# Expert weights split while the dense batches run, and the hidden rows turned by VectorE

## The diff under test

- From chunk 8 on, one "unit" of the expert weights (128 x 512, 256 KB) is split in each of 128 chunks: loaded, its hi part made by ScalarE and its lo part by GpSimd, and hi and lo together (512 KB) stored to `w_split` in DRAM. In the expert part the split weights of an expert (8.4 MB, twice the raw bytes) are read straight into a slot of `W`, in 512 KB pieces; VectorE splits none.
- In tiles 2 to 35 VectorE turns the hidden rows (`turn_he`, 16 transposes of 32 x 256 for a tile) in place of TensorE. Tiles 0, 1 and from 36 on still use TensorE. ScalarE and GpSimd split the turned rows in two halves; ScalarE's copy of the raw turned rows falls away in tiles 2 to 35.
- The rows of x2 are turned into the half of `A` that the running batch doesn't use, not into `xr`; so `xr` is free, and the x columns of batch t+2 are asked for at the start of batch t+1 and not after its rows are stored.

The diff, cut to its core:

```diff
-    ECHUNKS = 2 * ECH
-    RING = 4
     EW = 4 * K * FE
+    UNIT = 512
+    UNITS = 2 * K * FE // UNIT
+    SLOTS = 4
+    SPLIT_FROM = 8
+    NQ = E * UNITS
+    LAYER_16 = 16 * UNITS // 2
+    HALF = P // 2
...
+    w_split = nc.dram_tensor("w_split", [E, P, EW], F32).ap()
...
-            spare = dense.enter_context(nc.sbuf_tensor("spare", [P, 4 * CH], F32R))
+            units = dense.enter_context(nc.sbuf_tensor("units", [P, SLOTS, 2 * UNIT], F32R))
...
-        x2_rows = xr[:].rearrange("p (t m) -> p t m", m=P)
+        x2_rows = [Araw[:, 2048 * i:2048 * (i + 1)].rearrange("p (t m) -> p t m", m=P) for i in range(2)]
...
-        raw = [xn[:, 0:1024], xn[:, 1024:2048], sp1[:], xr[:, 0:1024]]
+        unit = [units[:, i, :].bitcast(F32) for i in range(SLOTS)]
+        unit_lo = [units[:, i, 0:UNIT] for i in range(SLOTS)]
+        unit_hi = [units[:, i, UNIT:2 * UNIT] for i in range(SLOTS)]
+        unit_raw = [units[:, i, 0:UNIT].bitcast(F32) for i in range(SLOTS)]
+        W1 = [W[:, EW * i:EW * i + EW // 2].bitcast(F32) for i in range(2)]
+        W2 = [W[:, EW * i + EW // 2:EW * (i + 1)].bitcast(F32) for i in range(2)]
...
+        def raw_unit(q):
+            e, i = q // UNITS, q % UNITS
+            return w_experts[e, i // 2 * P:(i // 2 + 1) * P, UNIT * (i % 2):UNIT * (i % 2 + 1)]
+
+        def split_unit(e, n):
+            return w_split[ds(e, 1), :, 2 * UNIT * n:2 * UNIT * (n + 1)].rearrange("o p n -> (o p) n")
...
-            for t in range(1, B):
-                if t + 1 < B:
+            def store_unit(q):
+                sp.wait_ge(unit_lo_made, q + 1)
+                sp.dma_start(w_split[q // UNITS, :, 2 * UNIT * (q % UNITS):2 * UNIT * (q % UNITS + 1)], unit[q % SLOTS]
+                             ).then_inc(unit_stored[q % SLOTS], 16)
+
+            def load_unit(q):
+                if q >= SLOTS:
+                    sp.wait_ge(unit_stored[q % SLOTS], 16 * (q // SLOTS))
+                sp.dma_start(unit_raw[q % SLOTS], raw_unit(q)).then_inc(unit_loaded[q % SLOTS], 16)
+
+            for c in range(SPLIT_FROM - 2, FC * B + FC // 2 + 1):
+                t, f = c // FC, c % FC
+                if 0 <= c - SPLIT_FROM - 1 < NQ:
+                    store_unit(c - SPLIT_FROM - 1)
+                if 0 <= c - SPLIT_FROM + 2 < NQ:
+                    load_unit(c - SPLIT_FROM + 2)
+                if 1 <= t and f == 0 and t + 1 < B:
                     sp.wait_ge(G_done, NB * t)
                     load_state(t + 1)
-                store_rows(t - 1)
-                if t + 1 < B:
-                    sp.wait_ge(x2_stored, ROWS_16 * t)
+                    sp.wait_ge(A_lo_made, t + 1)
                     load_xT(t + 1)
+                if 1 <= t and f == 6:
+                    store_rows(t - 1)
+                if 1 <= t and f == 7 and t + 1 < B:
                     sp.wait_ge(sums_done, t + 1)
                     load_x(t + 1)
...
+            def load_W1(e, i):
+                for n in range(UNITS // 2):
+                    sp.dma_start(W1[i][:, 2 * UNIT * n:2 * UNIT * (n + 1)], split_unit(e, n)).then_inc(w1_loaded[i], 16)
+
+            def load_W2(e, i):
+                for n in range(UNITS // 2):
+                    sp.dma_start(W2[i][:, 2 * UNIT * n:2 * UNIT * (n + 1)], split_unit(e, UNITS // 2 + n)
+                                 ).then_inc(w2_loaded[i], 16)
+
+            for i in range(SLOTS):
+                sp.wait_ge(unit_stored[i], 16 * (NQ // SLOTS))
             e = expert_at(0)
-            for i in range(RING - 1):
-                sp.dma_start(raw[i], expert_chunk_at(e, i)).then_inc(raw_loaded[i], 16)
-            store_rows(B - 1)
-            sp.wait_ge(x2_stored, ROWS_16 * B)
-            sp.dma_start(raw[RING - 1], expert_chunk_at(e, RING - 1)).then_inc(raw_loaded[RING - 1], 16)
-            for c in range(RING, ECH + RING):
-                sp.wait_ge(chunks_split, c - RING + 1)
-                sp.dma_start(raw[c % RING], expert_chunk_at(e, c)).then_inc(raw_loaded[c % RING], 16)
+            sp.wait_ge(h_done, FC * B)
+            load_W1(e, 0)
+            sp.wait_ge(h_done, FC * (B + 1))
+            load_W2(e, 0)
...
-            with sp.Fori(2, E) as p:
+            sp.wait_ge(g_used, FC * (B + 1))
+            load_W1(e, 1)
+            load_W2(e, 1)
+            sp.wait_ge(tables_ready, 1)
+            for p in range(2, E):
+                i = p % 2
                 e = expert_at(p)
-                for i in range(ECHUNKS):
-                    sp.wait_ge(chunks_split, p * ECHUNKS + (i - RING + 1))
-                    sp.dma_start(raw[i % RING], expert_chunk_at(e, i)).then_inc(raw_loaded[i % RING], 16)
+
+                end = sp.value_load(ends_i[0:1, p - 2:p - 1], min_val=0, max_val=CAPT)
+                sp.wait_ge(w1_loaded[i], LAYER_16 * (p // 2 + i))
+                sp.wait_ge(he_done, end + 1)
+                load_W1(e, i)
+                sp.wait_ge(w2_loaded[i], LAYER_16 * (p // 2 + i))
+                sp.wait_ge(tile_done, end + 1)
+                load_W2(e, i)
...
+            def he_lo_of(j, turned_by_PE=None):
+                if turned_by_PE is not None:
+                    pool.wait_ge(he_raw_copied, turned_by_PE)
+                for i in range(2):
+                    cols = slice(HALF * i, HALF * (i + 1))
+                    pool.wait_ge(he_hi_made, j * 2 + (i + 1))
+                    nc.gpsimd.tensor_tensor(he_lo[:, :, cols], h_raw[:, :, cols], he_hi[:, :, cols],
+                                            ALU.subtract).then_inc(he_lo_made, 1)
+
+            def unit_lo_of(q):
+                pool.wait_ge(unit_hi_made, q + 1)
+                nc.gpsimd.tensor_tensor(unit_lo[q % SLOTS], unit_raw[q % SLOTS], unit_hi[q % SLOTS],
+                                        ALU.subtract).then_inc(unit_lo_made, 1)
...
+                if 0 <= c - SPLIT_FROM < NQ:
+                    unit_lo_of(c - SPLIT_FROM)
...
             def make_A_hi(b):
                 act.wait_ge(a_back_made, b)
+                if b > 1:
+                    act.wait_ge(x2_stored, ROWS_16 * (b - 1))
...
-            def expert0_hi(chunks):
-                for i in chunks:
-                    act.wait_ge(raw_loaded[i % RING], 16 * (i // RING + 1))
-                    nc.scalar.copy(slot_hi(0, i), raw[i % RING]).then_inc(e0_hi_made, 1)
+            def unit_hi_of(q):
+                act.wait_ge(unit_loaded[q % SLOTS], 16 * (q // SLOTS + 1))
+                nc.scalar.copy(unit_hi[q % SLOTS], unit_raw[q % SLOTS]).then_inc(unit_hi_made, 1)
...
-            def relu(j):
+            def relu(j, after_dve=False):
                 act.wait_ge(he_done, j + 2)
+                if after_dve:
+                    act.wait_ge(he_half_turned, j * 2 - 2)
                 nc.scalar.activation(h_rows.rearrange("p (b n) -> p b n", b=2), PHE, ACT.Relu).then_inc(relu_done, 1)
 
-            def he_copies(j, first=False):
-                act.wait_ge(he_turned, j + 1)
-                if not first:
-                    act.wait_ge(he_lo_made, j)
-                nc.scalar.copy(he_hi, PHT).then_inc(he_hi_made, 1)
-                nc.scalar.copy(h_raw.rearrange("p (k s) -> p k s", k=KE), PHT).then_inc(he_raw_made, 1)
+            def he_copies_of_PE(j, n):
+
+                act.wait_ge(he_turned, n)
+                if n > 1:
+                    act.wait_ge(he_lo_made, j * 2)
+                for i in range(2):
+                    cols = slice(HALF * i, HALF * (i + 1))
+                    nc.scalar.copy(he_hi[:, :, cols], PHT[:, :, cols]).then_inc(he_hi_made, 1)
+                nc.scalar.copy(h_raw, PHT).then_inc(he_raw_copied, 1)
+
+            def he_copies(j):
+                for i in range(2):
+                    cols = slice(HALF * i, HALF * (i + 1))
+                    act.wait_ge(he_half_turned, j * 2 + (i - 1))
+                    if i == 0:
+                        act.wait_ge(tile_done, j + 1)
+                    nc.scalar.copy(he_hi[:, :, cols], h_raw[:, :, cols]).then_inc(he_hi_made, 1)
...
-            def split_chunk(e, s, i, hi_by_act=False):
-
-                if hi_by_act:
-                    dve.wait_ge(e0_hi_made, i + 1)
-                else:
-                    c = (e - 1) * ECHUNKS + i
-                    dve.wait_ge(raw_loaded[i % RING], (e * (ECHUNKS // RING) + (i // RING + 1)) * 16)
-                    nc.vector.tensor_copy(slot_hi(s, i), raw[i % RING]).then_inc(hi_made, 1)
-                    dve.wait_ge(hi_made, c + 1)
-                nc.vector.tensor_tensor(slot_lo(s, i), raw[i % RING], slot_hi(s, i), ALU.subtract
-                                        ).then_inc(chunks_split, 1)
+            def turn_he(j):
+                dve.wait_ge(relu_done, j + 1)
+                dve.wait_ge(he_lo_made, j * 2)
+                for i in range(2):
+                    for g in (2 * i, 2 * i + 1):
+                        for q in range(P // Q):
```

(159 more changed lines are left out.)

## What the kernel has to compute

```python
# attention, for each of 8 batches and 8 heads: x [512, 64], state [32, 64]
xread = softmax(scale * x @ state.T) @ state
sread = softmax(scale * state @ x.T) @ x
x = concat([xread, sread])                    # 8 * 544 = 4352 tokens of 512
# dense block: w_in [512, 2048], w_out [2048, 512]
h = x @ w_in
x = (h - tanh(h)) @ w_out
# experts: w_gate [512, 8], w1 [8, 512, 1024], w2 [8, 1024, 512]
logits = x @ w_gate
idx, gate = argmax(logits, 1), softmax(logits)[idx]
for e in range(8):
    out[idx == e] = gate * (relu(x[idx == e] @ w1[e]) @ w2[e])
```

## Where the time went without the edit

| what | value |
| --- | --- |
| time, median of 3 runs | 1167.62 us (1165.69 to 1167.96) |
| the profiled execution | 1165.36 us |
| its span | 1163.6 us |
| granted TensorE clock, mean | 0.999 |
| PE busy | 1147.0 us (99%) |
| DVE busy | 702.6 us (60%) |
| ACT busy | 650.9 us (56%) |
| POOL busy | 522.3 us (45%) |
| DMA moved | 89.72 MB, 77 GB/s on the mean; 337 GB/s in the first fortieth of the span |
| chain that ended last | PE 95%, DVE 3%, ACT 1%, issue 1% |
| all waits of PE | under 12 us, the longest 3.2 us |
| turn_h's transposes on PE | 312, eight for each of 39 tiles |
| VectorE's splits for W | 28 + 14 + 14 casts, 32 + 16 + 16 subtractions |
| POOL's g_lo of 128x512 | x128, 1296 ns each |
| ACT's cast of 128x512 (g_hi) | x128, 634 ns each |

### Profiler output for the unedited kernel

How to read it: one execution, slowest core, us unless ns; L and a number is a source line. 1 busy time by engine, 2 the same in 40 slices (tenths; PEclk the granted TensorE clock), 3 DMA queues, 4 the chain that set the end, 5 groups by cost and what they waited for, 6 DMA issues and landing times.

```text
span 1163.6 us, 19863 instructions
## 1 busy us (share of the span) xinstructions
PE 1147.0 (99%) x6494; PEld 912.0 (78%) x6495; DVE 702.6 (60%) x949; ACT 650.9 (56%) x1139; POOL 522.3 (45%) x384
## 2 busy tenths in 40 slices
PE   7999999999999999999999999999999999999997
PEld 5777777777777777777778877888888888888886
DVE  6897887979888788788876676000605041391400
ACT  5777766776767767676655643333343333333432
POOL 5552334443344334433433445444545454554544
PEclk9999999999999999999999999999999999999999
DMA  9400303003012030030110436111524232362311
GB/s 337 138 1 1 112 1 93 20 2 111 1 39 74 1 110 3 12 99 1 38 55 14 132 100 199 36 45 45 161 70 139 80 128 91 117 219 82 98 36 43
DMA packets 54401, 89.72 MB, mean 77 GB/s; under 512 B 16833, under 2 KB 34883, under 8 KB 53317
## 3 DMA queue, kind: packets, MB, share of 16 engines
q1 hardware_dynamic: 35140, 68.76, 18.3%
q0 software_dynamic: 7568, 20.03, 5.1%
q10 hardware_dynamic: 11632, 0.15, 0.5%
HBM read 70.21 MB, written 20.02 MB: 78 GB/s over the span
## 4 chain that ended last, share of the span: by engine, by line
PE 95%; DVE 3%; ACT 1%; issue 1%; DMA 0%; POOL 0%; DVEq 0%; POOLq 0%; ACTq 0%
PE ps L1222 90%; PE ps L1521 3%; PE ps L1303 1%; DVE u L1073 1%; PE ps L1252 1%; DVE u L1075 0%; DVE u L1070 0%; DMA sT<-in_state_cols 0%; ACT u L707 0%; ACT u L704 0%; POOL g_lo L616 0%; ACT big L708 0%; DVE r L956 0%; DVE xx L892 0%; DVE order L1098 0%
## 5 line engine op out<-in xcount | busy, mean ns | idle before, releaser
L1222 PE MATMUL ps<-W,A 128*128 (+1 forms) x1872 | 447.0, 394 | 1.9 <-ACT A L752 1.3
L1222 PEld LDWEIGHTS ps<-W,A 128*128 128x128 f32 x1872 | 345.5, 188 | 71.7 <-issue 2.6
L616 POOL TENSOR_TENSOR g_lo<-u,g_hi 128x512 fp32r<-128x512 f32 (+1 forms) x144 | 178.5, 1240 | 381.8 <-PE ps L1222 270.1
L1222 PE MATMUL ps<-g_hi,wout 128*128 128x512 f32 x1024 | 338.0, 391 | 0.4 <-POOL g_lo L616 0.4
L1222 PEld LDWEIGHTS ps<-g_hi,wout 128*128 128x128 f32 x1024 | 192.2, 188 | 42.3 <-POOL g_lo L616 1.4
L1073 DVE COPY_PREDICATED u<-big,th 128x512 f32<-128x512 uint8 (+1 forms) x144 | 204.3, 1419 | 23.0 <-DVE u L1070 22.9
L1222 PE MATMUL ps<-A,G 128*128 128x512 f32 (+1 forms) x774 | 204.6, 399 | 6.2 <-DVE u L1075 5.1
L1222 PE MATMUL ps<-g_lo,wout 128*128 128x512 f32 x512 | 199.3, 389 | 0.0
L1222 PEld LDWEIGHTS ps<-A,G 128*128 128x128 f32 x774 | 138.7, 188 | 67.7 <-issue 32.8
L1059 DVE CAST W<-xn 128x1024 fp32r<-128x1024 f32 x28 | 21.5, 767 | 269.3 <-PE ps L1222 269.1
L704 ACT ACTIVATE u<-ps 128x512 f32<-128x512 f32 (+1 forms) x144 | 83.3, 579 | 136.0 <-PE ps L1222 120.5
(11 more groups left out here) (187 smaller groups left out, 1153.8 us busy)
## 6 DMA issues: line engine op xcount, KB each, us to landing
xn<-in_w_experts SPq DMA_DIRECT2D x32, 512.0 KB, 3.8
xr<-in_x_cols SPq DMA_DIRECT2D x16, 512.0 KB, 4.2
xn<-in_x_rows SPq DMA_DIRECT2D x8, 1024.0 KB, 7.2
x_rows<-xr SPq DMA_DIRECT2D x32, 256.0 KB, 4.2
sp<-in_w_experts SPq DMA_DIRECT2D x16, 512.0 KB, 3.9
xr<-in_w_experts SPq DMA_DIRECT2D x16, 512.0 KB, 4.4
win<-in_w_in SPq DMA_DIRECT2D x4, 1024.0 KB, 12.0
Araw<-in_w_out SPq DMA_DIRECT2D x6, 512.0 KB, 7.5
```

Of the source, the lines that this page charges most:

```text
L616: nc.gpsimd.tensor_tensor(g_lo[:, c % GR, 0:n], u[:, c % 2, 0:n], g_hi[:, c % GR, 0:n], ALU.subtract).then_inc(g_lo_made, 1)
L1222: return nc.tensor.matmul(o, l, r, start=start, stop=stop)
```

## A guess before measuring

TensorE was taken to bound the kernel from end to end, 1147.0 of 1163.6 us busy. The sum was 1167.6 - 33.7 (transposes gone) + 4 (stalls) = 1138 us, range 1131 to 1157.

## Measured

The edit cost 2.9% of the run time.

The changed kernel takes 1200.77 us (median of 4 runs, 1199.12 to 1205.21) against 1167.79 us for the kernel before (median of 4 runs, one more than in the table above): 1.0291 of the time before, 95% interval 1.0261 to 1.0322. It is slower by 33 us. Its profiled execution took 1199.12 us, with a span of 1197.4 us.

The account below looks back on a forecast made before the run.

Parts of the forecast that it names:

- 4 us of stalls come back: Whole kernel: the sum added 4 us for stalls in the dense part and around the experts' weights.
- That TensorE would be freed, and VectorE in time: Tiles 2 to 35: TensorE saves 34 x 0.99 = 33.7 us; VectorE's sixteen transposes, 6.6 us a tile, finish before gemm2.
- the 3 us spare: Expert tiles: hi part ready some 8.6 us after gemm1(j); gemm2(j) starts 11.26 us plus turn_rows' 0.6 later.
- "1 or 2" us of stalls in the expert part: Expert part: 1 or 2 us lost where the first expert's 8.4 MB arrive late or a short expert ends early.
- The burst at the first expert: Start of the expert part: the first expert's 8.4 MB might arrive late, within the allowance of 1 or 2 us.
- "1 to 4 us of stalls" in the dense part: Dense part: DMA has room, but units can come late behind the row stores, costing 1 to 4 us.
- the strongest way to slower: Dense part: each GpSimd subtraction holds VectorE 1.3 us more, some 75 us in all, ending near 1208 us; slower: chance 0.13.
- The share of DMA: Dense part: DMA gains 768 KB a chunk, 163 GB/s, and would be about 0.7 busy, leaving room.

## Afterwards

### Why the prediction was wrong

It said: without TensorE's transposes 33.7 us go, 4 us of stalls come back, 1138 us. Measured: 1200.77 us.

- **That TensorE would be freed, and VectorE in time: right in kind, oversized.** It counted 34 tiles at 0.99 us. It is 32 tiles (2 to 33), and a tile shrinks by 0.88 us, from 12.25 to 11.37; with the weight pieces of experts 2 to 7 cut to 16 columns the tiles from 3 on took 28.4 us less than before. VectorE's transposes were put at 0.41 us each and took 0.436, and the 3 us spare sufficed (the terms given for it, 1.03 + 6.6 + 0.6, add up to 8.2 and not 8.6 us, which makes it a little more). With TensorE turning the rows of every tile again, and nothing else changed, the kernel took 1218.8 us.
- **"1 or 2" us of stalls in the expert part, should the first expert's weights come late or a short expert end early: the step that failed, and the main cause of the outcome.** The weights were judged by whether they arrive in time for their products, and they do (1.0 us of waits for them). What they do to other transfers was not asked. The next tile's token list and then its rows are two small DMAs in series: in the median 1.7 and 3.6 us in the kernel before, 1.7 and 3.4 in the changed one. At the end of the first expert, with 4.2 MB of weights queued, they took 5.47 and 6.20 us. That overruns a tile, and TensorE stood still for up to 9.0 us, 27.7 us in eight waits, and after the longer waits its granted clock was lower for some microseconds. With the weight pieces of experts 2 to 7 cut to 16 columns, and nothing else, the kernel took 1161.8 us: 39 of the changed kernel's 1200.8 us hang on them. Depth of the queue and amount of bytes both count: with the same bytes asked for in pairs the waits for gathers fell from 27.7 to 10.7 us, but those for weights rose from 1.0 to 8.6, and the kernel took 1187.0 us.
- **The burst at the first expert** was in the forecast as weights that come late. They did not. The second expert's 8.4 MB, queued just behind, lay ahead of the table entries (7.52 us to land), the token list (7.6 us) and the gather (6.10 us) of tile 3, and the way from the relu of tile 0 to that of tile 3 grew by 11.4 us. With the second expert's weights asked for after that gather, tile 3 came on time and tile 4 came 6.6 us late instead.
- **"1 to 4 us of stalls" in the dense part: undersized.** It was 15.1 us, of which 1.8 stood there before a unit was split. The forecast feared units late behind row stores, but most of the cost was GpSimd: with its new subtraction cut to 16 columns the dense part ended 11.8 us sooner, some 10 of them owed to the cut, and the kernel took 1190.1 us. The last 3.2 us stay open. The mechanism was the one named as the strongest way to slower (1208 us), but at about a seventh of its 75 us: the predicated copy's mean rose by 32 ns and not by 1.3 us, while some copies waited out two subtractions and small VectorE operations grew from 158 to 1241 ns. That the measured time is near that rival's is luck: it got there by another road.
- **The share of DMA** was forecast for the dense part ("about 0.7 busy: room"), and rightly: it was 0.65 at 205 GB/s. It was never asked for the bursts, where it was 0.98 to 1.03 at 366 to 405 GB/s.

The kernel before also fetched weights at an expert's end, but half the bytes, and VectorE's splits paced them: a chunk was asked for only when the one four places earlier was split. Beside four such chunks, from 832.6 to 843.6 us, its token list landed in 1.7 us and its gather in 4.6. From tile 5 on every tile took 12.25 or 12.26 us. Moving the split off VectorE took that brake away. The shorter tile took slack away too, but is not needed for the stalls: with TensorE turning the rows again, and tiles of 12.25 to 12.30 us, TensorE still waited 16.8 us for gathers.

The Trainium skill (DMA: Bandwidth & Descriptors, section Queues, rings and completion order) says that a DMA engine takes turns between its queue rows and drains a packet of one before it turns to the next. The traces agree as far as they reach: a 1 KB load in another queue landed 3.8 us later beside a full weight queue (5.47 against 1.7 us), though it did not wait for all 4.2 MB: it landed at 839.4 us, and by 843.6 only 3.7 MB had moved. No run here shows the turns themselves.

The Trainium skill (SBUF — State Buffer, section SBUF: two separate sides) says that VectorE and GpSimd share a pair of ports as an exclusive lock for a whole instruction, also where VectorE has two SBUF inputs and GpSimd reads SBUF. The trace agrees that one waits out the other: a predicated copy that took 0.73 us with GpSimd idle took 3.25 us beside two subtractions, and ended 0.61 us after the second. The Trainium skill says there too that whichever starts first gets the pair. The trace does not bear that out: the copy's record starts 0.11 us before the first subtraction's, and yet it was the copy that ended last.

### What to carry to other kernels

Before a bulk transfer is made bigger or freed from its brake, list the small DMAs that the next step waits for, sum those that are in series, and compare the sum with the step; here 5.3 us (the medians, 1.7 and 3.6) of a tile of 12.25 became 12.4 of 11.37. Moving a burst helps little where every step has such a pair: 4 us here. Spreading it gave back 14 of 39 us, as the weights then came late. Asking for the small transfers a step earlier was not tried. Read DMA's share in the stretch where the burst falls, not over the stage.

### What the runs showed that was not expected

- Token list and gather slow down although they use other queues than the weights: 1.7 to 5.47 us and 3.4 to 6.20 us, beside weights at about 400 GB/s.
- A wait of TensorE can cost more than its length: after one of 9.0 us the granted clock was 0.83 on the mean in the next tile, and 48 matmuls took 13.34 us in place of 11.16. After waits of 2.4 to 2.7 us they took 11.16 to 11.18.
- VectorE operations on two elements a row can take 1.2 us beside GpSimd's subtraction (158 to 1241 ns for the 128x2 addition).
